# Expert steps: the halves of the next x moved to the front, the transposes ahead of the first product, both weight maxima in one step

### Which function is being tuned?

```python
def reference(**kwargs):
    attn_out = _attn_ref(**attn_kwargs)
    B, H, S, D = attn_out.shape               # 8, 8, 576, 64
    x = np.ascontiguousarray(attn_out.transpose(0, 2, 1, 3)).reshape(B * S, H * D)
    x = _moe_ref(x=x, **moe_kwargs)
    return _moe2_ref(x=x, **moe2_kwargs)

def _moe_ref(x, w_gate, w_output_gate, w1, w2):   # x (4608, 512); w1 (8, 512, 1024); w2 (8, 1024, 512)
    ...
    for e in range(E):
        mask = e_idx == e
        if not mask.any():
            continue
        h = np.maximum(x[mask] @ w1[e], 0.0)
        ye = h @ w2[e]
        out[mask] = gate_w[mask, None] * eom[mask, e, None] * ye
    return out.astype(np.float32)

def _moe2_ref(x, w_in, w_out):                # 512 -> 2048 -> 512
    h = x @ w_in
    g = h * (1.0 / (1.0 + np.exp(-h)))
    return (g @ w_out).astype(np.float32)
```

### What does the change do?

On ScalarE and VectorE the work on the next `x` comes first in each step. On ScalarE the copy of the turned `x` (`xT`) and the high half of `x` now stand before the high halves of the second weight matrix and before the Relu. On VectorE the low half of `x` now stands right behind its scale, before the low halves and maxima of the weights and before the low half of `h`. On TensorE the eight transposes of the next `x` stand before the first product, except in step 0. The maximum of the first weight matrix moves from the end of step `m-1` to step `m`, beside that of the second; with it one table look and branch of VectorE per step falls away. No arithmetic is added or removed, and no buffer or load is changed.

```diff
@@ TensorE
+        def turn(m, u):
+            n = m + 1
+            pe.wait_ge(xlow_done, n + 1)
+            wait(pe, xT_ready, n)
+            for c in range(KC):
+                for h in range(2):
+                    to = (2 * c + h) * P
+                    mm = m_.transpose(ps_x[:, to:to + P], x16[:, h, c * P:(c + 1) * P], t.ident16[:])
+            mm.then_inc(xT_ps, 1)
...
+            early = not (isinstance(m, int) and m == 0)
+            if past is None and alive(m, u, past, 1) and early:
+                turn(m, u)
             if past is None and alive(m, u, past, 0):
                 pe.wait_ge(t.wsplit_done, need)
                 pe.wait_ge(xT_ready, m + 1)
...
-            if past is None and alive(m, u, past, 1):
-                n = m + 1
-                pe.wait_ge(xlow_done, n + 1)
...
-                mm.then_inc(xT_ps, 1)
+            if past is None and not early:
+                turn(m, u)
@@ ScalarE
+            if past is None and alive(m, u, past, 1):
+                act.wait_ge(xT_ps, m + 2)
+                wait(act, h_ps, 2 * m)
+                a.copy(xT[1 - u][:].bitcast(F32), ps_x[:].bitcast(F32)).then_inc(xT_ready, 1)
+            if past is None and alive(m, u, past, 2):
+                n = m + 2
+                act.wait_ge(xscale_done, n + 1)
+                wait(act, xT_ps, n)
+                act.sem_inc(passed, 1)
+                a.copy(t.ids[:, bass.ds(n, 1)], x_sb[u][:, DM:DM + 1])
+                a.activation(x16[:, 0, :], x_sb[u][:, 0:DM], ACT.Copy, scale=xscale[:, 0:1]).then_inc(xhigh_done, 1)
             if past is None and steps(m, -1):
 
                 j = act.value_load(t.split_job[0:1, bass.ds(m - 1, 1)], min_val=0, max_val=E)
...
-            if past is None and alive(m, u, past, 1):
-                act.wait_ge(xT_ps, m + 2)
...
-            if past is None and alive(m, u, past, 2):
-                n = m + 2
-                act.wait_ge(xscale_done, n + 1)
...
@@ VectorE
+            if past is None and alive(m, u, past, 2):
+                dve.wait_ge(xhigh_done, m + 3)
+                v.scalar_tensor_tensor(x16[:, 1, :], x_sb[u][:, 0:DM], xscale[:, 0:1], x16[:, 0, :],
+                                       ALU.mult, ALU.subtract).then_inc(xlow_done, 1)
             if past is None and steps(m, -1):
 
                 j = dve.value_load(t.split_job[0:1, bass.ds(m - 1, 1)], min_val=0, max_val=E)
...
                 with dve.If(j < E):
-                    largest_by_partition(t, dve, v, j, 1)
+                    for k in range(2):
+                        largest_by_partition(t, dve, v, j, k)
                 dve.sem_inc(passed, 1)
...
-            if past is None and alive(m, u, past, 2):
-                dve.wait_ge(xhigh_done, m + 3)
-                v.scalar_tensor_tensor(x16[:, 1, :], x_sb[u][:, 0:DM], xscale[:, 0:1], x16[:, 0, :],
-                                       ALU.mult, ALU.subtract).then_inc(xlow_done, 1)
...
-            if past is None and steps(m, 1):
-                j = dve.value_load(t.max_job[0:1, bass.ds(m + 1, 1)], min_val=0, max_val=E)
-                with dve.If(j < E):
-                    largest_by_partition(t, dve, v, j, 0)
-                dve.sem_inc(passed, 1)
```

More of the change, by code:

```diff
@@ L1341, in step @@
                     a.activation(ps_h[:, u, half, :], ps_h[:, u, half, :], ACT.Relu, scale=DOWN).then_inc(h_ready, 1)
-            if past is None and alive(m, u, past, 1):
-                act.wait_ge(xT_ps, m + 2)
-                wait(act, h_ps, 2 * m)
-                a.copy(xT[1 - u][:].bitcast(F32), ps_x[:].bitcast(F32)).then_inc(xT_ready, 1)
             if past is None and alive(m, u, past, 0):
```

### What does the profiler show before the change?

The page is one execution under the profiler, slowest core; times in us unless marked ns, Lnnn a source line. Parts: engine busy times, 40 slices in busy tenths (PEclk is TensorE's granted clock), DMA queues, the critical chain, the costliest instruction groups (busy, mean ns, idle before and its releaser), DMA issues. The chain is left out here.

```text
span 1596.2 us, 25806 instructions
## 1 busy us (share of the span) xinstructions
PE 1438.3 (90%) x7665; PEld 750.5 (47%) x7666; DVE 809.7 (51%) x1427; ACT 541.2 (34%) x827; POOL 216.7 (14%) x328
## 2 busy tenths in 40 slices
PE   5978973787969888999959999999999999999998
PEld 4867863333424333444424444444444444444443
DVE  4978897674676756433333242424243434343323
ACT  2645543343433343333223232323232232323222
POOL 5774622011111111211100000000000000000000
PEclk9988987799989999999979999999999999999999
DMA  9585923566365662434420010100000000000000
GB/s 294 128 255 163 291 87 121 165 186 173 85 183 173 176 178 69 112 89 106 93 79 27 1 53 1 53 0 36 16 26 26 26 26 26 26 26 0 25 2 27
DMA packets 138760, 144.86 MB, mean 91 GB/s; under 512 B 87632, under 2 KB 104016, under 8 KB 136400
## 3 DMA queue, kind: packets, MB, share of 16 engines
q1 hardware_dynamic: 45904, 91.55, 17.7%
q10 hardware_dynamic: 83200, 20.98, 7.4%
q0 software_dynamic: 9600, 31.63, 6.1%
HBM read 91.35 MB, written 31.81 MB: 77 GB/s over the span
## 5 line engine op out<-in xcount | busy, mean ns | idle before, releaser
L1565 PE MATMUL ps_hf<-yT,wi 128*128 (+1 forms) x1728 | 397.4, 380 | 0.0
L1578 PE MATMUL ps_o<-wo,act 128*128 128x512 f16 x1728 | 396.5, 379 | 0.9 <-DVE act L1711 0.9
L1706 DVE SCALAR_TENSOR_TENSOR act_f<-ps_hf,unit,sig 128x512 f32<-128x512 f32 x144 | 108.1, 751 | 377.4 <-ACT sig L1629 376.8
L1578 PEld LDWEIGHTS ps_o<-wo,act 128*128 128x128 f16 x1728 | 168.9, 98 | 205.3 <-DVE act L1711 1.9
L1290 PE MATMUL ps_he<-w,xT_e 128*128 x960 | 229.0, 398 | 37.3 <-issue 15.2
L1565 PEld LDWEIGHTS ps_hf<-yT,wi 128*128 128x128 f16 x1728 | 168.1, 98 | 195.1 <-issue 1.3
L1629 ACT ACTIVATE sig<-ps_hf,h_scale 128x512 f32<-128x512 f32 x144 | 99.0, 688 | 385.3 <-PE ps_hf L1565 385.3
L1310 PE MATMUL ps_ye<-w,hT_e 128*128 x960 | 222.0, 389 | 0.8 <-DMA hT_e<-h 0.6
L1290 PEld LDWEIGHTS ps_he<-w,xT_e 128*128 128x128 f16 x960 | 95.9, 102 | 166.2 <-issue 67.6
L1711 DVE TENSOR_TENSOR act<-act_f,act 128x512 f16<-128x512 f32 x144 | 99.8, 693 | 106.8 <-ACT act L1640 106.8
L1310 PEld LDWEIGHTS ps_ye<-w,hT_e 128*128 128x128 f16 x960 | 94.3, 100 | 111.7 <-issue 12.6
(11 more groups left out here) (215 smaller groups left out, 1155.0 us busy)
## 6 DMA issues: line engine op xcount, KB each, us to landing
raw<-in_moe_w SPq DMA_DIRECT2D x16, 2048.0 KB, 9.3
x_sb<-x_sorted POOLq DMA_DIRECT2D x44, 258.0 KB, 4.0
raw<-in_k SPq DMA_DIRECT2D x12, 768.0 KB, 9.5
raw<-in_v SPq DMA_DIRECT2D x12, 768.0 KB, 11.6
y_in<-y_rows SPq DMA_DIRECT2D x9, 1024.0 KB, 4.9
out<-o_sb SPq DMA_DIRECT2D x9, 1024.0 KB, 3.8
w<-in_q SPq DMA_DIRECT2D x8, 640.0 KB, 8.8
w<-in_q SPq DMA_DIRECT2D x8, 512.0 KB, 9.4
```

The source lines that it names most:

```text
L1565: mm = m.matmul(ps_h[:, f % 2, :], t.wi16[:, wh, c, f * P:(f + 1) * P], yT[:, par, (2 * c + yh) * GROUP:(2 * c + yh + 1) * GROUP] if isins ...
L1578: mm = m.matmul(ps_o[:, j, :], act16[ah][f % 2][:, j * P:(j + 1) * P], t.wo16[:, wh, f, :], start=(f == 0 and ah + wh == 0), stop=(f == FC ...
L1706: v.scalar_tensor_tensor(act_f[f % 2][:], ps_h[:, f % 2, :], unit[:, b:b + 1], sig[f % 2][:], ALU.mult, ALU.mult).then_inc(act_done, 1)
```

### How long did it take before?

| what | before |
|---|---|
| device time, median of 3 runs | 1601.97 us (1595.55 to 1606.61) |
| the profiled execution: its own time | 1597.97 us |
| the profiled execution: its span | 1596.2 us |
| PE busy | 1438.3 us (90%) |
| DVE busy | 809.7 us (51%) |
| ACT busy | 541.2 us (34%) |
| POOL busy | 216.7 us (14%) |
| first product of the experts (L1290), PE | 229.0 us, 960 matmuls |
| second product of the experts (L1310), PE | 222.0 us, 960 matmuls |
| low halves of the weights (L154), DVE | 73.8 us, 32 instructions |
| maximum by partition of the weights (L135), DVE | 61.9 us, 14 instructions |

### Faster or slower?

Run time went up by 2.4%.

| | before | after |
|---|---|---|
| device time, median | 1601.57 us (1595.55 to 1606.61) | 1638.74 us (1637.48 to 1641.45) |
| ratio to before | 1 | 1.0236, 95% interval 1.0198 to 1.0274 |
| span of the profiled execution | 1596.2 us | 1636.9 us |
| DVE, first low half of a weight matrix, start | 274.37 us | 279.43 us |
| DVE, first maximum of the feed-forward network, start | 816.57 us | 857.34 us |

The change made the kernel 37 us slower. TensorE's own busy time hardly moved (1438.3 us before, 1439.8 us after), so the loss is waiting and not slower matmuls. Of the 40.7 us between the two profiled spans 35.7 us lie in the expert stage. The other 5 us lie ahead of it, where the change does nothing: over the eight profiles of this study the stage begins anywhere from 274.4 to 279.4 us.

The account below looks back on a forecast made before the run. TensorE was taken as held up by x and weight handling on VectorE and ScalarE, VectorE pacing much of the stretch; 47.5 less 30 less some 4 us is 13 us gained, giving 1589 us, range 1568 to 1609.

Parts of the forecast that it names:

- only the part with weight work can change: Expert stage up to about 640 us: only this first part, where x and weights hold up TensorE, can gain.
- TensorE's 47.5 us of waits for x: First part of expert stage: 35.4 us for the low half, 12.1 us for turned x; most expected to go.
- VectorE's wait for the high half of h would shrink: First part of expert stage: VectorE's 49.5 us of waiting should shrink, since the first product ends sooner; no size given.
- The price of the hand-over: VectorE waits each step for ScalarE's high half of x: estimated 1.2 us over some 25 steps, 30 us lost.
- two maxima in a row cost some 4 us: Two weight maxima of 4.42 us each precede VectorE's low half of h; some 4 us of new waits for h.
- the table look that falls away: VectorE's dropped table look per step, priced at under 3 us.
- The case named against it: VectorE paces throughout, TensorE's waits only change names, half of 30 us hand-over added: 1617 us; slower by over 1%: 0.16.

### Why was the prediction wrong?

The main cause: the change put a wait for ScalarE's high half of x into the front of VectorE's step, and VectorE, more than TensorE, sets the pace while weights are prepared: in the changed kernel TensorE waits 82.6 us for VectorE's low half of x between 270 and 640 us, and VectorE 1.2 us for TensorE directly. The new wait is 51.4 us in 25 steps there, where there were 2.1 us before. The kernel went from 1601.57 to 1638.74 us. In a pair of kernels that differ only in whether VectorE makes the low half of x early or at its old place, both with the transposes of the old kernel and the rest of the change, the early place took 1646.30 us and the old one 1622.49 us.

That is not all of it. With both maxima in one step alone the kernel took 1603.49 us; with ScalarE's new order as well 1622.49 us; with VectorE's early low half as well 1646.30 us; with the early transposes too, which is the whole change, 1638.74 us. So the early low half is the largest step, 23.8 us, and ScalarE's new order took some 19 us before it, while VectorE's wait for the high half was 2.1 us. ScalarE stood 102.3 us waiting for the transposes there, which in the whole change is 8.6 us (both between 270 and 680 us), so how much of these 19 us is left in the whole change is not shown.

The parts don't add up, they meet: the new order of x alone, with the weight maxima as before, took 1622.80 us; the two maxima in one step alone took 1603.49 us; both together 1638.74 us. Over the kernel before that is 22 us, 3 us and 37 us: the whole exceeds the sum of the parts by some 12 us, a figure that the spread of the runs leaves uncertain by several us, and the traces put it in one place. In five steps ScalarE issues the DMA that turns h right behind the load of a second weight matrix, and that issue holds ScalarE for 6.5 to 7.1 us. In the old kernel VectorE made the first matrix's maximum (4.41 us) meanwhile, in four of its five such steps. In the changed one it soon has nothing left to do there but wait for ScalarE, 5.05 to 6.19 us each time, 27.8 us in the five steps. With that maximum alone put back these five waits came to 11.2 us, and the time fell by 16 us. With the load of the second matrix cut to an eighth the issues took at most 3.1 us, and the changed order was 24 us slower than the old one in place of 37 us.

Point by point:

- That only the part with weight work can change was right: from 700 to 760 us, with the weights done, the kernels issue 315 and 316 matmuls.
- That most of TensorE's 47.5 us of waits for x would go was the step that failed. The 12.1 us for the copy of the turned x went to 0.9 us, but the 35.4 us for the low half of x rose to 82.6 us. These waits were counted as time to be regained, though the prediction itself said that VectorE paces much of the stretch. TensorE was ahead here, and its waits showed by how much: VectorE's longer step lengthened them, wherever the transposes stood. With the transposes put back between the products TensorE waited 70.9 us for x between 270 and 680 us, in the kernel before 47.5 us.
- That VectorE's wait for the high half of h would shrink was right: 49.5 to 38.2 us. It is a fraction of what was added, and whether the product ended sooner or VectorE itself came later was not told apart.
- The price of the hand-over, 1.2 us in each of some 25 steps or 30 us, was right for the usual step and missed five: without the 27.8 us of those, 20 waits took 23.6 us, 1.2 us each. In all the term was 51.4 us. The old trace held what was missed: the issue that takes ScalarE 6.48 us stands in it, but it cost less there (with the load of the second matrix cut to an eighth the old kernel gained 15 to 17 us, the changed one 30 us), and it was not followed to what the new order would put behind it.
- That two maxima in a row cost some 4 us, ahead of the low half of h, fits the run with them alone: a ratio of 1.0018 (0.9999 to 1.0036), which is 3 us and hardly clear of nothing, the table look that falls away included. With the new order the move cost 16 us, by a way that the forecast did not have: the maximum no longer covered the long issue.
- The forecast of 1589 us with a range of 1568 to 1609 us was on the wrong side. The case named against it, that VectorE sets the pace and TensorE's waits only change their names, is what happened. It was priced at 1617 us, since it added only half of the 30 us of hand-over and nothing for the long issues.

The early transposes were not the fault: with them put back between the products and the rest of the change kept, the kernel took 1646.30 us, against 1638.74 us with the whole change.

What the long issue waits for inside the queues isn't settled. In the changed kernel the issue ended 7.8 to 8.7 us after the load of the second matrix was issued, in all five steps. These five loads landed 9.5 to 11.2 us after they were issued, so each issue ended some 1 to 3 us before its load was in. The Trainium skill, "DMA: Bandwidth & Descriptors", section "Issuing engines are not separate DMA queues", says that transfers started by different engines run on the same 16 DMA engines and interleave, and that the time to start one is usually small beside the transfer. That the engines are shared fits the runs: the issue became short when another queue's load was cut. That starting one is usually cheap fits most steps here (1.3 to 2.1 us in the changed kernel, beside a median of 4.3 us to landing) and not these five (6.5 to 7.1 us beside 10.6 to 11.4 us). But the load isn't the whole condition: behind the last expert's load, 1.23 us after it was issued, the issue took 1.64 us, though h then took 14.9 us to land turned.

How the remaining 24 us split between the plain hand-over of 1.2 us a step and the high halves of the second weight matrix, which ScalarE now makes after those of x, was not measured apart. Two figures lean to the hand-over, without showing it. VectorE's waits for ScalarE's high halves of weights rose from 17.2 to 32.3 us between 270 and 680 us, but 14.3 us of idle time before the same work, for which the trace names no releaser, went, so this idle time hardly moved (31.5 to 32.3 us). With the small loads VectorE waited 36.8 us for the high half of x and 36.0 us for that of h in the changed order, 2.1 and 53.1 us in the old one: some 18 us more in the sum.

### What carries over to other kernels?

First ask which engine sets the pace in the stretch, and price a new order by what it puts into that engine's step: a wait for another engine ahead of its own work comes in every step, less what it takes off later waits (here 51.4 us of new waits and 37 us of time), while the waits of an engine that is ahead need not be there to be regained. When work is moved to the front of an in-order engine, look at what stands just before the new place; a slow DMA issue that cost little beside other work is passed on to everyone who waits for what now follows it. And a piece of work that looks misplaced may be what covers such a gap, so the two moves are to be tried singly and together.

### What did the runs show of the hardware that was not expected?

The issue of the DMA that turns h (128 x 2048 float16, SBUF to SBUF) from ScalarE took 1.3 to 2.1 us in most steps of the changed kernel and 6.5 to 7.1 us in five of the six where another engine had issued a 2048 KB load 1.2 to 2.2 us before; in the sixth it took 1.64 us, and why is open. In the kernel before it took 4.8 to 7.8 us behind five such loads and 1.52 us behind the sixth. In the five ScalarE did nothing else meanwhile: its next instruction began 0.1 to 0.2 us after the issue ended. With the loads cut to 256 KB no issue was longer than 3.1 us between 270 and 680 us.
